# Router logits of a fused attention and mixture-of-experts kernel: router columns stationary, turned rows moving, scores turned back

## Chip, core and metric

The kernel runs on one core of a Trainium2 chip. The metric is device microseconds for one execution of the whole program. Five engines work side by side from their own instruction streams and meet at semaphores: TensorE (PE, with its weight loads shown as PEld), VectorE (DVE), ScalarE (ACT), GpSimd (POOL) and SyncE (SP, which issues most DMAs).

## What is computed

Three stages follow one another; all data are 32-bit floats.

```
xread, sread = two-way attention between x [8,8,512,64] and state [8,8,32,64]
x  = concatenation, as 8 * (512 + 32) = 4352 rows of 512
xn = x / rms(x) * rms_g
x  = (silu(xn @ w_gate) * (xn @ w_val)) @ w_out          # 512 -> 1536 -> 512
keep   = x @ w_skip > 0
logits = x[keep] @ w_gate2                               # 512 -> 8 experts
e      = argmax(logits);  p = softmax(logits)[e]
out[keep] = x + p * (relu(x @ w1[e]) @ w2[e])            # 512 -> 1024 -> 512
```

The change is in the product that gives keep and logits: one matrix `wr` of 512 x 9, the column of `w_skip` and the eight router columns, against every row.

## The kernel before

The first two stages run tile by tile. Tiles t = 0 to 7 have 512 rows (four chunks of 128) and come from one batch each; tile 8 has the 256 rows of the state slots (two chunks). For each tile the hidden dimension of 1536 is cut into 12 blocks f. `up(t, 0, f)` (gate) and `up(t, 1, f)` (value) are 12 matmuls of 512 columns each into the banks `ps_g` and `ps_v`; every product is three passes over a split into a high and a low part. ACT and DVE make the hidden block of it (`gate`: sigmoid on ACT, then a product on DVE; `hidden`: product on DVE, rounding on ACT, remainder on DVE), and `down(t, f)` adds it into the four banks `ps_o[0..3]`, 12 matmuls for a tile of four chunks. The products of `up` may not begin before `ps_g` or `ps_v` is read: `gmul` and `hmul` tell it.

The order on every engine is written out by hand. Between the blocks lie numbered slots, in which the attention of tile t + 1 is done piece by piece (`att`), its first piece in slot 0, which comes after `down(t, 0)`. Slots 0 to 15 hold attention for t below 7; tile 8 uses slots 0 to 7 for the routing of tile 7.

The router of tile t - 1 runs inside `front(t)`, the first blocks of tile t. ACT has copied the rows of tile t - 1 out of `ps_o` to `y` (`rows_out`). PE then does, in this order: `up(t,0,0)`; `rows_turned(t-1)`, 16 transposes of 128 x 128 into `ps_o`; `up(t,1,0)`; `logits(t-1)`, for each of four chunks four matmuls with the turned rows stationary (128 columns) and `wr` moving (9 columns); `up(t,0,1)`; `rank(t-1)`, two small matmuls into `ps_a` that count rows per expert; `up(t,1,1)`; `down(t,0)`; slot 0. A matmul of 32-bit floats that are not split stands in the trace as two passes.

DVE copies the turned rows to SBUF (`turned_copies`, four of 128 x 512), then the logits of each chunk (`route_copies`), and finds the expert of each row in seven small instructions (`route_max`, `route_pick`, `route_mask`; the last writes `oh`, which `rank` reads). After `gate(t,1)` it runs `label`, `rank_totals` and `rank_places`, 14 small instructions that end in `place`, the position of each row in a list sorted by expert. POOL scatters the rows to `sorted_rows` by it.

Three waits tie the routing to the rest. `down(t, 0)` overwrites `ps_o` and waits until the logits of tile t - 1 are copied. `att` for tile n >= 2 begins in slot 0 of tile n - 1 and writes `ps_a`, so PE waits there until `place` of tile n - 2 is done:

```
if n and g == 0:
    pe.wait_ge(xt_lo, k_at(n - 1, KD - 1))
    if n >= 2:
        pe.wait_ge(rt, rt_at(n - 2, "place"))
```

`turn_in(t)`, at the end of a tile, has the same wait. After tile 8 its own router runs with nothing beside it, its rows are scattered, and the third stage (lines from 462 on) begins: rows of one expert at a time, 24 tiles of 128 rows, with weights that SP loads into buffers that earlier stages leave free. Buffer 4 of these loads is `xat`.

Of the kernel before, what the change touches and what calls it, by code (L numbers as in the profile page):

```python
# [13 lines left out]
P = 128  # L14
# [8 lines left out]
def build(nc, x, state, w_gate, w_val, w_out, rms_g, w_skip, w_router, w1, w2, out):  # L23
    B, H, S, DH = x.shape
# [39 lines left out]
    with top:  # L64
        def sem(name):
            return top.enter_context(nc.semaphore(name))

        def sb(stack, name, shape, dt=F32):
            return stack.enter_context(nc.sbuf_tensor(name, shape, dt))
# [36 lines left out]
        def bank(name):  # L106
# [14 lines left out]
        stats = [[sb(mlp, f"st_{what}{i}", [P, w]) for what, w in (("m", CH * HG), ("s", CH * HG), ("t", 4))]  # L121
                 for i in range(2)]
        ss = sb(mlp, "ss", [P, CH + 1])


        early = ExitStack()
# [71 lines left out]
        h_hi_done, h_lo_done = sem("h_hi_done"), sem("h_lo_done")  # L198
        y_cp, out_st, slot8_ld, out_st8 = sem("y_cp"), sem("out_st"), sem("slot8_ld"), sem("out_st8")
        yt_ps, yt_cp, lg_ps = sem("yt_ps"), sem("yt_cp"), sem("lg_ps")  # L200
        rt, rt_pe, rt_act, scatter = sem("rt"), sem("rt_pe"), sem("rt_act"), sem("scatter")

        m_const, m_first, m_tab, m_pad = sem("m_const"), sem("m_first"), sem("m_tab"), sem("m_pad")
# [12 lines left out]
        def chunks_of(t):  # L216
            return CH if t < B else CS
# [19 lines left out]
        def c_at(t, c):  # L237
            return t * CH + c + 1

        def rt_steps(t):  # L240
            chunks = [f"{{}}{c}" for c in range(chunks_of(t))]
            return ([n.format("lg") for n in chunks] + ["max", "z", "pr", "win", "pick", "mk", "oh", "ids"]
                    + (["adv"] if t < B else []) + ["sum", "eps", "rec", "p0"] + [n.format("c") for n in chunks]
                    + ["add", "mul", "at", "off", "place"])

        def rt_at(t, step):
            return t * len(rt_steps(0)) + rt_steps(t).index(step) + 1
# [26 lines left out]
        def pe_program(pe):  # L274
# [99 lines left out]
            def down(t, f):  # L374
                if t == 0:
                    pe.wait_ge(w_lo, blocks_for(2, f))
                pe.wait_ge(h_lo_done, f_at(t, f))
                whi, wlo = (a[:, f, :] for a in wo_s)
                if f == 0 and t:
                    pe.wait_ge(rt, rt_at(t - 1, f"lg{CH - 1}"))  # L380
                for c in range(chunks_of(t)):
                    hhi, hlo = (a[:, f % 2, c * P:(c + 1) * P] for a in h_s)
                    pe.matmul(ps_o[c][:, :], hhi, whi, start=(f == 0), stop=False)  # L383
                    pe.matmul(ps_o[c][:, :], hhi, wlo, start=False, stop=False)  # L384
                    last = pe.matmul(ps_o[c][:, :], hlo, whi, start=False, stop=(f == FC - 1))  # L385
                    if f == FC - 1:
                        last.then_inc(o_done, 1)
                if f < FC - 1:
                    last.then_inc(o_done, 1)

            def rows_turned(t):
                for c in range(chunks_of(t)):
                    pe.wait_ge(y_cp, c_at(t, c))
                    for k in range(KD):
                        last = pe.transpose(ps_o[c][:, k * P:(k + 1) * P], y[:, c, k * P:(k + 1) * P], ident[:, :])
                    last.then_inc(yt_ps, 1)

            def logits(t):
                for c in range(chunks_of(t)):
                    pe.wait_ge(yt_cp, c_at(t, c))  # L400
                    for k in range(KD):
                        last = pe.matmul(ps_o[c][:, 0:1 + E], yts[c][:, k * P:(k + 1) * P], wr[:, k, :],  # L402
                                         start=(k == 0), stop=(k == KD - 1))
                    last.then_inc(lg_ps, 1)

            def rank(t):
                w = chunks_of(t) * E
# [5 lines left out]
            def front(t):  # L413
                up(t, 0, 0)
                if t:
                    rows_turned(t - 1)
                up(t, 1, 0)
                if t:
                    logits(t - 1)
                up(t, 0, 1)  # L420
                if 0 < t < B:
                    rank(t - 1)

            pe.wait_ge(pool_set, N_SET)
            for seg in range(N_SEG):
# [6 lines left out]
            for t in range(T):  # L432
                front(t)
                for f in range(1, FC):
                    if f > 1:
                        up(t, 0, f)
                        for s in slots_after_up(f):
                            slot(t, s)
                    up(t, 1, f)
                    if f < FC - 1:  # L440
                        down(t, f - 1)
                        for s in slots_after_down(f):
                            slot(t, s)
                if t + 1 < B:
                    pe.wait_ge(att_nrm, (t + 1) * (CH + 1) + CH)
                elif t + 1 == B:
                    pe.wait_ge(slot8_ld, 16)
                if t < B:
                    turn_in(t + 1, 0)
                    turn_in(t + 1, 1)  # L450
                down(t, FC - 2)
                if t < B:
                    turn_in(t + 1, 2)
                    turn_in(t + 1, 3)
                down(t, FC - 1)
            rows_turned(B)
            logits(B)
            rank(B)


# [75 lines left out]
        def act_program(act):  # L536
# [93 lines left out]
            def front(t):  # L630
                gate(t, 0)
                hidden(t, 0)
                if 0 < t < B:
                    route_exp(t - 1)
                gate(t, 1)

            for seg in range(N_SEG):
                for g in range(G):
# [107 lines left out]
        def dve_program(dve):  # L746
# [107 lines left out]
                                  ALU.subtract).then_inc(h_lo_done, 1)  # L854

            def turned_copies(t):
                for c in range(chunks_of(t)):
                    dve.wait_ge(yt_ps, c_at(t, c))
                    dve.tensor_copy(yts[c], ps_o[c][:, :]).then_inc(yt_cp, 1)

            def per_row(ap, C):
                return ap.unsqueeze(2).broadcast_to([P, C, E])

            def route_copies(t):
                for c in range(chunks_of(t)):
                    dve.wait_ge(lg_ps, c_at(t, c))
                    dve.tensor_copy(lg[:, c, :], ps_o[c][:, 0:1 + E]).then_inc(rt, 1)

            def route_max(t):
                C = chunks_of(t)  # L870
                sc_logits, z = lg[:, 0:C, 1:], rz[:, 0:C, :]
                dve.wait_ge(rt, rt_at(t, f"lg{C - 1}"))
                dve.tensor_reduce(r1[:, 0:C], sc_logits, AX, ALU.max).then_inc(rt, 1)
                dve.wait_ge(rt, rt_at(t, "max"))
                dve.tensor_tensor(z, sc_logits, per_row(r1[:, 0:C], C), ALU.subtract).then_inc(rt, 1)
# [63 lines left out]
            def front(t):  # L939
                gate(t, 0)  # L940
                if t:
                    turned_copies(t - 1)
                hidden(t, 0)
                if t:
                    route_copies(t - 1)
                    if t < B:
                        route_max(t - 1)
                        route_pick(t - 1)
                        route_mask(t - 1)
                gate(t, 1)  # L950
                if 0 < t < B:
                    label(t - 1)
                    rank_totals(t - 1)
                    rank_places(t - 1)

            def by_row(ap, rows):
                return ap.unsqueeze(1).broadcast_to([P, rows, E])
# [49 lines left out]
            for t in range(T):  # L1007
                front(t)
                for f in range(1, FC):
                    if f > 1:  # L1010
                        gate(t, f)
                        for s in slots_after_up(f):
                            slot(t, s)
                    hidden(t, f)
                    if f < FC - 1:
                        for s in slots_after_down(f):
                            slot(t, s)
                if t < B:
                    for k in range(KD):
                        split_in(t + 1, k)  # L1020
            turned_copies(B)
            route_copies(B)
            route_max(B)
            route_pick(B)
# [213 lines left out]
        def sp_program(sp):  # L1238
# [67 lines left out]
            def load_weights(k, e):  # L1306
                for u in range(NU):
                    if not isinstance(k, int):
                        sp.wait_ge(m_wlo, (k - 1) * NU + u + 1)
                        sp.sem_inc(parked)  # L1310
                    elif u == 5:
                        sp.wait_ge(out_st8, B * 16)
                        sp.wait_ge(m_xa, 16)
                    src, rows = ((w1_rows, D), (w2_rows, FE))[u // (NU // 2)]
                    n_rows = rows * 2 // NU
                    sp.dma_start(
                        raw[u].rearrange("p (k f) -> p k f", k=n_rows // P),
                        src[bass.ds(e * rows + u % (NU // 2) * n_rows, n_rows), :].rearrange(
                            "(k p) f -> p k f", p=P)).then_inc(m_raw[u], 16)
                    if isinstance(k, int) and u == 3:  # L1320
                        store_slot_rows()
# [53 lines left out]
```

## Time and profile before

| | |
|---|---|
| median of 3 timed runs | 1426.82 us (1425.01 to 1427.94) |
| profiled execution, its own time | 1429.77 us |
| its span, first to last instruction | 1427.9 us |
| mean granted TensorE clock over the span | 0.973 of full |
| PE busy | 1368.2 us, 96% of the span |
| DVE busy | 576.4 us, 40% |
| ACT busy | 454.6 us, 32% |

Where a row of the next section is of the page's first part, it gives an engine's busy time, its share of the span and its instructions. The page's slice line gives forty digits, one for each fortieth of the span, in tenths. The chain of waits in order of time gives a start, a duration, and the work on the chain there. A row of the view by stretches gives the stretch, its length, busy time of PE, PEld, DVE, ACT and POOL with instructions started in it, then the granted clock, the DMA share and GB/s. A row of the timeline gives start, duration, engine, line and instruction, and in brackets the idle time before it and who ended it. A row by line gives least, median and greatest duration in ns.

### The profile page before, as it was taken

The numbers are of one execution on the slowest core, as the hardware profiler recorded it, in microseconds if no ns is written. First come the engines' busy times: TensorE is split into PE (matmuls) and PEld (weight loads), VectorE is DVE, ScalarE is ACT, GpSimd is POOL, SyncE is SP. The second block draws the span as 40 slices with busy tenths as digits, with TensorE's granted clock in tenths as the row PEclk, the third lists the DMA queues.
The fourth block names the chain that finished last, engine by engine and source line by source line (L and its number), as shares of the span: only waits on it lengthen the run. The fifth ranks groups of instructions, "written<-read, shape, count | busy, mean of one in ns | idle before, by whom it ended". The sixth has DMA issues, their size and how long they took to land.

```text
span 1427.9 us, 20350 instructions
## 1 busy us (share of the span) xinstructions
PE 1368.2 (96%) x7088; PEld 1148.5 (80%) x7089; DVE 576.4 (40%) x1150; ACT 454.6 (32%) x748; POOL 88.8 (6%) x119
## 2 busy tenths in 40 slices
PE   5699999999999999999999999999996899999996
PEld 4588888888888888888888888888895688888885
DVE  3465334343333334333423433332345622444524
ACT  2444323332332233233323333311222511422322
POOL 0000010001001000100100000010011011111111
PEclk9899999999999999999999999999997899999998
DMA  2332020020002002000200200000034822524520
GB/s 68 102 94 67 2 62 1 1 63 31 0 6 88 0 1 63 31 0 9 85 1 0 63 30 1 27 21 0 30 120 168 311 65 66 170 81 170 176 74 26
DMA packets 72449, 84.80 MB, mean 59 GB/s; under 512 B 43103, under 2 KB 43103, under 8 KB 72384
## 3 DMA queue, kind: packets, MB, share of 16 engines
q1 hardware_dynamic: 62080, 59.83, 13.4%
q0 software_dynamic: 6560, 17.23, 3.5%
q10 hardware_dynamic: 3744, 6.84, 1.7%
q8 instruction: 45, 0.74, 0.2%
q14 instruction: 20, 0.16, 0.0%
HBM read 57.22 MB, written 30.99 MB: 62 GB/s over the span
## 4 chain that ended last, share of the span: by engine, by line
PE 89%; DVE 3%; DMA 3%; issue 2%; ACT 1%; SPq 1%; ACTq 1%; DVEq 0%; POOL 0%; POOLq 0%
PE ps_g L369 7%; PE ps_g L371 7%; PE ps_g L370 7%; PE ps_v L369 6%; PE ps_v L371 6%; PE ps_v L370 6%; PE ps_o L383 6%; PE ps_o L384 6%; PE ps_o L385 6%; PE ps_o L512 3%; PE ps_o L514 2%; PE ps_o L513 2%; PE ps_o L402 2%; PE ps_b L330 2%; PE ps_b L306 2%
## 5 line engine op out<-in xcount | busy, mean ns | idle before, releaser
L845 DVE TENSOR_TENSOR hraw<-ps_g,hraw 128x512 f32<-128x512 f32 (+1 forms) x108 | 71.5, 662 | 328.0 <-ACT hraw L608 328.0
L369 PE MATMUL ps_g<-weights_sb 128*128 128x512 f32 (+1 forms) x432 | 175.2, 406 | 0.9 <-DVE hraw L845 0.9
L369 PE MATMUL ps_v<-weights_sb 128*128 128x512 f32 (+1 forms) x432 | 171.9, 398 | 0.0
L371 PE MATMUL ps_g<-weights_sb 128*128 128x512 f32 (+1 forms) x432 | 168.4, 390 | 0.0
L370 PE MATMUL ps_g<-weights_sb 128*128 128x512 f32 (+1 forms) x432 | 168.0, 389 | 0.0
L371 PE MATMUL ps_v<-weights_sb 128*128 128x512 f32 (+1 forms) x432 | 164.2, 380 | 0.0
L615 ACT ACTIVATE h_hi<-hraw 128x512 fp32r<-128x512 f32 (+1 forms) x108 | 65.7, 608 | 308.5 <-DVE hraw L851 308.5
L370 PE MATMUL ps_v<-weights_sb 128*128 128x512 f32 (+1 forms) x432 | 163.2, 378 | 0.0
L383 PE MATMUL ps_o<-weights_sb,h_hi 128*128 128x512 f32 x408 | 160.4, 393 | 0.0
L385 PE MATMUL ps_o<-weights_sb,h_lo 128*128 128x512 f32 x408 | 159.0, 390 | 0.0
L384 PE MATMUL ps_o<-weights_sb,h_hi 128*128 128x512 f32 x408 | 158.9, 390 | 0.0
L608 ACT ACTIVATE hraw<-ps_g 128x512 f32<-128x512 f32 (+1 forms) x108 | 61.9, 574 | 269.2 <-PE ps_g L371 269.2
L851 DVE TENSOR_TENSOR hraw<-ps_v,hraw 128x512 f32<-128x512 f32 (+1 forms) x108 | 71.2, 660 | 117.4 <-PE ps_v L371 117.3
L853 DVE TENSOR_TENSOR h_lo<-hraw,h_hi 128x512 fp32r<-128x512 f32 (+1 forms) x108 | 71.6, 663 | 72.8 <-ACT h_hi L615 72.8
L369 PEld LDWEIGHTS ps_g<-weights_sb 128*128 128x128 f32 x432 | 84.5, 196 | 16.9 <-DVE hraw L845 1.3
L371 PEld LDWEIGHTS ps_g<-weights_sb 128*128 128x128 f32 x432 | 84.1, 195 | 17.3
L370 PEld LDWEIGHTS ps_g<-weights_sb 128*128 128x128 f32 x432 | 84.5, 196 | 14.4
L371 PEld LDWEIGHTS ps_v<-weights_sb 128*128 128x128 f32 x432 | 81.3, 188 | 16.5
L370 PEld LDWEIGHTS ps_v<-weights_sb 128*128 128x128 f32 x432 | 81.6, 189 | 13.7
L369 PEld LDWEIGHTS ps_v<-weights_sb 128*128 128x128 f32 x432 | 81.4, 188 | 13.1
L385 PEld LDWEIGHTS ps_o<-weights_sb,h_lo 128*128 128x128 f32 x408 | 76.6, 188 | 16.1
L383 PEld LDWEIGHTS ps_o<-weights_sb,h_hi 128*128 128x128 f32 x408 | 76.7, 188 | 15.4 <-DVE h_lo L853 0.5
(241 smaller groups left out, 2101.6 us busy)
## 6 DMA issues: line engine op xcount, KB each, us to landing
raw_sb<-in_moe_w SPq DMA_DIRECT2D x18, 512.0 KB, 4.9
xa<-in_x SPq DMA_DIRECT2D x64, 128.0 KB, 2.2
out<-y SPq DMA_DIRECT2D x8, 1024.0 KB, 4.7
xr<-sorted_rows ACTq DMA_DIRECT2D x26, 257.0 KB, 2.7
sorted_rows<-xres SPq DMA_DIRECT2D x8, 771.0 KB, 6.5
xres<-sorted_rows POOLq DMA_DIRECT2D x24, 257.0 KB, 3.0
y<-in_moe_w SPq DMA_DIRECT2D x12, 512.0 KB, 7.0
y<-in_moe_w_gate SPq DMA_DIRECT2D x12, 256.0 KB, 2.7
```

The lines of the kernel that those rows point to most:

```text
L369: pe.matmul(ps[:, 0:w], whi, xhi, start=(k == 0), stop=False)
L370: pe.matmul(ps[:, 0:w], whi, xlo, start=False, stop=False)
L371: last = pe.matmul(ps[:, 0:w], wlo, xhi, start=False, stop=(k == KD - 1))
L383: pe.matmul(ps_o[c][:, :], hhi, whi, start=(f == 0), stop=False)
L384: pe.matmul(ps_o[c][:, :], hhi, wlo, start=False, stop=False)
L385: last = pe.matmul(ps_o[c][:, :], hlo, whi, start=False, stop=(f == FC - 1))
L512: pe.matmul(ps_y[:, :], ht_s[0][:, f, :], hi, start=(f == 0), stop=False)
L608: act.activation(hraw[:, 0:w], ps_g[:, 0:w], ACT.Sigmoid).then_inc(sig, 1)
L615: act.activation(h_s[0][:, f % 2, 0:w], hraw[:, 0:w], ACT.Copy).then_inc(h_hi_done, 1)
L845: dve.tensor_tensor(hraw[:, 0:w], ps_g[:, 0:w], hraw[:, 0:w], ALU.mult).then_inc(gmul, 1)
L851: dve.tensor_tensor(hraw[:, 0:w], ps_v[:, 0:w], hraw[:, 0:w], ALU.mult).then_inc(hmul, 1)
L853: dve.tensor_tensor(h_s[1][:, f % 2, 0:w], hraw[:, 0:w], h_s[0][:, f % 2, 0:w], ALU.subtract).then_inc(h_lo_done, 1)
```

## The change

The operands of the router product change places. `wr` (9 columns) becomes the stationary operand and 512 turned rows move past it, so four matmuls give the logits of a tile as 9 x 512. For this `rows_turned` fills one bank for each block k of 128 features, in place of one for each chunk, after a wait for all chunks. DVE copies the 9 x 512 to a new buffer `lgt` (`logits_out`), PE turns it back with four transposes of 9 x 128 (`logits_back`, after `up(t,0,1)`), and DVE copies the result, 128 x 36, in one instruction (`route_copies`).

Around it the order changes. On PE, `rank(t-1)` moves from behind `up(t,0,1)` to behind `up(t,1,1)`. On ACT, `gate(t,1)` comes ahead of `route_exp(t-1)`. On DVE, `gate(t,1)` comes ahead of `route_copies` and the seven instructions after it, and `label`, `rank_totals` and `rank_places` come behind `hidden(t,1)`. Tile 8 does `logits_out` and `logits_back` too, and SP holds weight load 4 until the logits of tile 8 exist, since all four turned buffers are now in use there.

```diff
-            return ([n.format("lg") for n in chunks] + ["max", "z", "pr", "win", "pick", "mk", "oh", "ids"]
+            return (["lg", "max", "z", "pr", "win", "pick", "mk", "oh", "ids"]
...
             def rows_turned(t):
+                for k in range(KD):
+                    for c in range(chunks_of(t)):
+                        if k == 0:
+                            pe.wait_ge(y_cp, c_at(t, chunks_of(t) - 1))
+                        last = pe.transpose(ps_o[k][:, c * P:(c + 1) * P], y[:, c, k * P:(k + 1) * P], ident[:, :])
+                    last.then_inc(yt_ps, 1)
+
+            def logits(t):
+                w = chunks_of(t) * P
+                for k in range(KD):
+                    pe.wait_ge(yt_cp, k_at(t, k))
+                    last = pe.matmul(ps_o[0][0:1 + E, 0:w], wr[:, k, :], yts[k][:, 0:w],
+                                     start=(k == 0), stop=(k == KD - 1))
+                last.then_inc(lg_ps, 1)
+
+            def logits_back(t):
+                pe.wait_ge(lgt_cp, t + 1)
                 for c in range(chunks_of(t)):
-                    pe.wait_ge(y_cp, c_at(t, c))
-                    for k in range(KD):
-                        last = pe.transpose(ps_o[c][:, k * P:(k + 1) * P], y[:, c, k * P:(k + 1) * P], ident[:, :])
-                    last.then_inc(yt_ps, 1)
-
-            def logits(t):
-                for c in range(chunks_of(t)):
-                    pe.wait_ge(yt_cp, c_at(t, c))
-                    for k in range(KD):
-                        last = pe.matmul(ps_o[c][:, 0:1 + E], yts[c][:, k * P:(k + 1) * P], wr[:, k, :],
-                                         start=(k == 0), stop=(k == KD - 1))
-                    last.then_inc(lg_ps, 1)
+                    last = pe.transpose(ps_o[1][:, c * (1 + E):(c + 1) * (1 + E)], lgt[:, c * P:(c + 1) * P],
+                                        ident[0:1 + E, 0:1 + E])
+                last.then_inc(lgr_ps, 1)
...
                 up(t, 0, 1)
-                if 0 < t < B:
-                    rank(t - 1)
+                if t:
+                    logits_back(t - 1)
...
                     up(t, 1, f)
+                    if f == 1 and 0 < t < B:
+                        rank(t - 1)
...
             def front(t):
                 gate(t, 0)
                 hidden(t, 0)
+                gate(t, 1)
                 if 0 < t < B:
                     route_exp(t - 1)
-                gate(t, 1)
...
             def turned_copies(t):
-                for c in range(chunks_of(t)):
-                    dve.wait_ge(yt_ps, c_at(t, c))
-                    dve.tensor_copy(yts[c], ps_o[c][:, :]).then_inc(yt_cp, 1)
+                w = chunks_of(t) * P
+                for k in range(KD):
+                    dve.wait_ge(yt_ps, k_at(t, k))
+                    dve.tensor_copy(yts[k][:, 0:w], ps_o[k][:, 0:w]).then_inc(yt_cp, 1)
+
+            def logits_out(t):
+                w = chunks_of(t) * P
+                dve.wait_ge(lg_ps, t + 1)
+                dve.tensor_copy(lgt[:, 0:w], ps_o[0][0:1 + E, 0:w]).then_inc(lgt_cp, 1)
...
             def route_copies(t):
-                for c in range(chunks_of(t)):
-                    dve.wait_ge(lg_ps, c_at(t, c))
-                    dve.tensor_copy(lg[:, c, :], ps_o[c][:, 0:1 + E]).then_inc(rt, 1)
+                C = chunks_of(t)
+                dve.wait_ge(lgr_ps, t + 1)
+                dve.tensor_copy(lg[:, 0:C, :].rearrange("p c e -> p (c e)"),
+                                ps_o[1][:, 0:C * (1 + E)]).then_inc(rt, 1)
...
                     turned_copies(t - 1)
                 hidden(t, 0)
                 if t:
+                    logits_out(t - 1)
+                gate(t, 1)
+                if t:
                     route_copies(t - 1)
                     if t < B:
                         route_max(t - 1)
                         route_pick(t - 1)
                         route_mask(t - 1)
-                gate(t, 1)
-                if 0 < t < B:
-                    label(t - 1)
-                    rank_totals(t - 1)
-                    rank_places(t - 1)
...
                     hidden(t, f)
+                    if f == 1 and 0 < t < B:
+                        label(t - 1)
+                        rank_totals(t - 1)
+                        rank_places(t - 1)
...
+                    elif u == 4:
+                        sp.wait_ge(lg_ps, T)
```

## Rows read from the trace of the kernel before

**Rows 1.** The page: PE's busy time, granted clock in slices, chain of waits by engine.
```profile
PE 1368.2 (96%) x7088; PEld 1148.5 (80%) x7089; DVE 576.4 (40%) x1150; ACT 454.6 (32%) x748; POOL 88.8 (6%) x119
...
PEclk9899999999999999999999999999997899999998
...
PE 89%; DVE 3%; DMA 3%; issue 2%; ACT 1%; SPq 1%; ACTq 1%; DVEq 0%; POOL 0%; POOLq 0%
```

**Rows 2.** Chain of waits in order of time: router transposes of four tiles, two other pieces.
```profile
181.20 1.75 PE ps_o L395 x16
...
482.99 0.86 PE ps_a L337 x4
...
678.84 1.75 PE ps_o L395 x16
683.33 3.48 PE ps_o L402 x32
...
801.23 1.75 PE ps_o L395 x16
...
926.80 1.75 PE ps_o L395 x16
```

**Rows 3.** View by stretches: three tile fronts of 24 us, one stretch of stage three.
```profile
424.00:448.00 24.00, 24.00 (x119) 20.67 (x118) 11.29 (x37) 7.56 (x12) 0.00 (x0) 0.86 0.34 91
...
673.00:697.00 24.00, 24.00 (x139) 20.84 (x138) 12.77 (x39) 9.22 (x14) 1.94 (x2) 1.00 0.37 101
...
921.00:945.00 24.00, 24.00 (x129) 20.68 (x127) 11.57 (x38) 8.80 (x13) 0.69 (x1) 0.93 0.20 66
...
1415.00:1418.00 3.00, 3.00 (x10) 2.36 (x9) 0.00 (x0) 0.00 (x0) 0.59 (x1) 0.62 0.00 0
```

**Rows 4.** Timeline of tile 5's front, from the last logits to slot 0.
```profile
686.84 0.17 DVE L867 COPY lg<-ps_o 128x9 f32<-128x9 f32 x1 [0.73 <-PE ps_o L402]
...
688.37 0.19 DVE L895 TENSOR_TENSOR oh<-oh,mk 128x32 f32<-128x32 f32 x1
...
689.50 0.30 PE L410 MATMUL ps_a<-oh,before 128*128 128x32 f32 x2
...
689.70 0.60 ACT L608 ACTIVATE hraw<-ps_g 128x512 f32<-128x512 f32 x1 [0.69 <-PE ps_g L371]
689.86 0.48 PE L369 MATMUL ps_v<-weights_sb 128*128 128x512 f32 x1
...
690.33 0.69 DVE L845 TENSOR_TENSOR hraw<-ps_g,hraw 128x512 f32<-128x512 f32 x1 [1.77 <-ACT hraw L608]
...
690.94 0.16 DVE L900 CAST y<-row_id 128x4 int32<-128x4 f32 x1
...
692.68 0.39 PE L383 MATMUL ps_o<-weights_sb,h_hi 128*128 128x512 f32 x1
...
693.78 0.16 DVE L937 TENSOR_TENSOR place<-r 128x4 uint32<-128x4 f32 x1
...
693.86 0.69 DVE L851 TENSOR_TENSOR hraw<-ps_v,hraw 128x512 f32<-128x512 f32 x1
...
695.25 0.69 DVE L853 TENSOR_TENSOR h_lo<-hraw,h_hi 128x512 fp32r<-128x512 f32 x1 [0.70 <-ACT h_hi L615]
695.40 0.38 PE L290 MATMUL ps_a<-ident,sd 128*128 128x128 f32 x2
```

**Rows 5.** Timeline of PE near the end: a wait of 2.23 us behind eight transposes.
```profile
1411.20 1.03 PE L501 MATMUL ps_o<-ident,xn 128*128 128x128 f32 x8
1414.47 0.49 PE L512 MATMUL ps_o<-weights_sb,h_hi 128*128 x1 [2.23 <-DVE h_lo L1095]
```

**Rows 6.** By line, start of the program: durations in ns of narrow-stationary passes.
```profile
L330 PE MATMUL ps_b<-xa,xat x32: 219/311/312, 34.1 to 37.1; 128*32 128x64 f32 x32
```

**Rows 7.** Timeline of tile 8's own router: its passes and its last copy.
```profile
1089.73 2.06 PE L402 MATMUL ps_o<-wr,soft 128*128 128x9 f32 x16 [0.17 <-DVE soft L859]
...
1091.83 0.17 DVE L867 COPY lg<-ps_o 128x9 f32<-128x9 f32 x1 [0.83 <-PE ps_o L402]
```

More of the change, by code:

```diff
@@ L123, in build @@
         ss = sb(mlp, "ss", [P, CH + 1])
+        lgt = sb(mlp, "lgt", [1 + E, S])
         early = ExitStack()
@@ L200, in build @@
         yt_ps, yt_cp, lg_ps = sem("yt_ps"), sem("yt_cp"), sem("lg_ps")
+        lgt_cp, lgr_ps = sem("lgt_cp"), sem("lgr_ps")
         rt, rt_pe, rt_act, scatter = sem("rt"), sem("rt_pe"), sem("rt_act"), sem("scatter")
@@ L379, in down @@
                 if f == 0 and t:
-                    pe.wait_ge(rt, rt_at(t - 1, f"lg{CH - 1}"))
+                    pe.wait_ge(rt, rt_at(t - 1, "lg"))
                 for c in range(chunks_of(t)):
@@ L457, in pe_program @@
             logits(B)
+            logits_back(B)
             rank(B)
@@ L871, in route_max @@
                 sc_logits, z = lg[:, 0:C, 1:], rz[:, 0:C, :]
-                dve.wait_ge(rt, rt_at(t, f"lg{C - 1}"))
+                dve.wait_ge(rt, rt_at(t, "lg"))
                 dve.tensor_reduce(r1[:, 0:C], sc_logits, AX, ALU.max).then_inc(rt, 1)
@@ L1021, in dve_program @@
             turned_copies(B)
+            logits_out(B)
             route_copies(B)
```

## The prediction

> **What bounds the kernel now.** I read the page first. PE is busy 96% of the span and holds 89% of the chain of waits, so a PE pass added or taken away in the first two stages counts in full, and DVE and ACT count only where PE waits for them. The slice line of the granted clock drops to 8 in single slices where the tiles change [rows 1]. So I went to the chain in order of time and took the router's transposes as a mark for each tile. From tile 5's mark to tile 6's it is 801.23 − 678.84 = 122.39 us; over six tiles it is 926.80 − 181.20 = 745.60 us, which is 11.26 more than six times 122.39 [rows 2]. The view by stretches says why. Of the eight tile fronts two show a clock of 1.00, four 0.93 and two 0.86; three of these stand in [rows 3], and 122.39 belongs to the one at 1.00. At 0.93 the clock was at 1.2 instead of 2.4 GHz long enough to lose 0.07 × 24 = 1.7 us, at 0.86 twice that. The six tiles hold seven such falls, 11.26 / 7 = 1.6 us each; tile 8's front has none and the one before it, at 921, has one. All eight falls come with the logits: 32 passes of 9 columns, 3.48 us in which PE streams little [rows 2]. They cost 11.3 + 1.6 = 12.9 us. That is what this change can win.
>
> **The logits.** Removed in each tile are 32 passes, 3.48 us [rows 2], 0.109 each. Added are four matmuls of two passes of 512 columns. The nearest row is the attention's 256-column product, four passes in 0.86 us, 0.215 each [rows 2]; twice as many columns, 0.43, times eight is 3.44 us. The product itself gains 0.04 us, which I count as nothing. Bounds: the row gives no reason for less than 3.4; if the clock still fell inside it, a fall's 1.6 us comes on top (a rival below).
>
> **The falls of the clock.** They should go with the narrow passes, as PE now streams 512 columns at a time. The doubt is the stationary side, 9 of 128 columns wide. The nearest row is a product with 32 stationary columns: at the start its passes last 311 ns and then 219, so the clock rose while PE did nothing but these and four transposes before them (its level is read from the durations; the clock column shows no fall there) [rows 6]. A narrow stationary operand did not keep the clock low. I take −12.9 us, with 0 as the other end.
> The Trainium skill speaks against the change here: "TensorEngine Tiling (Array Packing)", section Overview, counts a short stationary side as under-use of the array like a short moving one. No run here shows 9 columns; by that reading the falls would stay and the sum be that of the first rival.
>
> **The scores turned back.** Four transposes; such transposes take 1.75 / 16 = 0.109 us [rows 2]. That is 0.44 us, and 0.10 for the restart of a wide product behind narrow passes (`up` takes 2.82 us behind `rank`, `down` 2.72 behind `up`: 689.86, 692.68, 695.40 in [rows 4]). They stream only 9 columns, so 0.25 is the lower end, 0.7 the upper. Eight times 0.54 is +4.3 us. The copy `logits_out` before them, 0.69 us like other DVE copies of 512, lies under `up(t,0,1)`, which takes 2.8; without this cover it would cost 0.9 per tile. The copies of the turned rows stay four of the same size, under `up(t,1,0)`. `rows_turned` now waits for the last of ACT's four copies, which lies under `up(t,0,0)`. SP's new wait holds weight load 4, which was queued behind eight stores until after these logits anyway; I count 0.
>
> **Rank, moved.** I use tile 5's times as if the logits ended where they did [rows 4]. `up(t,0,1)` ends at 689.50, `logits_back` at 689.94, `up(t,1,1)` at 689.94 + 2.82 = 692.76. DVE's `gate(t,1)` ends at 691.02 as before, and the copy and seven instructions that end in `oh`, which ran from 686.84 to 688.56, 1.72 us, start at 690.94 and end at 692.66. So `rank` finds its input with 0.1 us to spare. Bounds 0 to 0.4 us per tile; I take 0. `rank` takes 0.36 (689.50 to 689.86), `down(t,0)` then 2.82, and PE reaches slot 0 at 695.94.
>
> **Place, moved: the new wait.** In slot 0 PE waits for `place`. Before, it was ready at 693.94, 1.46 us ahead of slot 0 at 695.40 [rows 4]. Now `hidden(t,1)` stands ahead of it on DVE. This can begin only when `up(t,1,1)` is done, plus the hand-over of 0.20 that the sigmoid shows (689.50 to 689.70): 692.96. Its two products with ACT's rounding between them took 693.86 to 695.94, 2.08 us, so DVE is free at 695.04, and `label` may start 0.08 before, as it did at 690.94. From there to the end of `place` it took 3.00 us (690.94 to 693.94). `place` comes at 697.96, and PE waits 697.96 − 695.94 = 2.0 us. Behind PE in slot 0 is the next attention's first piece and then `up(t,0,2)`; nothing else can run. The wait exists for t = 1 to 6: +12.1 us. Bounds 1.7 and 2.4 each, by the hand-overs.
>
> **What the wait does to the clock.** Near the end PE waits 2.23 us behind eight transposes [rows 5], and right after it the clock stands at 0.62 over 3 us [rows 3]. The new wait is slightly shorter, with six transposes behind it. Of the eight fronts with 3.5 us of narrow passes two had no fall, so it is partly chance. I take three falls of six: 3 × 1.6 = +4.8 us, bounds 0 and 9.7.
> The Trainium skill, "TensorE: Matmul & The Clock Gate", Part 4, says that transposes do not count as busy like other matmuls; the trace agrees as far as transposes preceded that fall. By this rule the new gap is 2.6 us and all six fall, 4.8 us more.
>
> **Tile 8's own router.** Nothing covers it. Its 16 passes took 2.06 us and the last copy ended at 1092.00 [rows 7]. Now: eight passes of 256 columns, 1.7 at full clock and 3.4 at half; copy out, two transposes and copy back add about 0.9. Scatter and loads behind it move along. I take +1.5 us, bounds 0.5 and 3.5.
>
> **Sum.** −12.9 + 4.3 + 12.1 + 4.8 + 1.5 = +9.8 us. The profiled execution took 1429.77 us, of which 1427.9 is span; it becomes 1439.6. The median of the timed runs lies 2.95 lower, so 1426.82 + 9.8 = 1436.6 us. A change of 0.2% (2.9 us) is about what a measurement of this kernel can tell from none.
>
> **Rivals.**
> - The clock still falls at the logits: +12.9, 1449.5 us. For it only the 9 columns; against it [rows 6]. 0.11.
> - The waits are there, but PE's clock stays up (at most one fall): 9.8 − 4.8 = +5.0, 1431.8 us. For it, the wait is shorter than the one of [rows 5]. 0.22.
> - Nearly every wait costs a fall: +14.6, 1441.4 us. 0.17.
> - The other side: `place` is no later than slot 0, because DVE's 14 small instructions run in the gap of `hidden(t,1)` or PE is held elsewhere. No wait, no falls: −12.9 + 4.3 + 1.5 = −7.1, 1419.7 us. It decides from a wait under 7.1 / 6 = 1.2 us per tile. DVE's order, written out, speaks against it: `place` would have to come 0.8 us sooner than every row says. 0.07.
> - The change does nothing in sum: waits near 1.5 us without falls, within 2.9 us of before. 0.05.
>
> **Chances.** My case, with two to four falls, has 0.38: 1434 to 1439 us. Together: faster 0.07; same 0.05 and a third of the second rival, 0.12; slower 0.81. The range of 1430 to 1444 leaves out the first and the fourth rival and a little of the second.
>
> **What would show it.** The profile after should have fronts at 1.00 through the logits; one pass of the logits at 0.43 us; an idle time of PE of 2.0 us before the first attention transposes of slot 0, six times, released by DVE's `place`; `rank` with hardly a wait; falls of the clock, if any, behind slot 0; and about 125 us from mark to mark without a fall, 126.5 with one. The prediction is wrong if PE does not wait in slot 0, or if the logits still bring the clock down.

## The result and the profile after

The changed kernel takes 1442.33 us, median of 4 runs (1441.97 to 1442.94), where the one before takes 1426.59 (4 runs): a ratio of 1.0111, 95% interval 1.0094 to 1.0129. It is slower by 15.7 us; 9.8 had been forecast. Timed again in a later set, between the experiments, it gave 1440.99 against 1429.73, a ratio of 1.0087 (1.0053 to 1.0122), or 11.3 us. The profiled execution took 1441.97 us, 1440.4 of it span; that of before took 1429.77 and 1427.9.

The page of the changed kernel, the lines that answer to [rows 1]:

```profile
PE 1365.5 (95%) x6922; PEld 1116.2 (77%) x6923; DVE 579.6 (40%) x1136; ACT 454.4 (32%) x748; POOL 88.8 (6%) x119
...
PEclk8899999999999999999999999999998899999998
...
PE 88%; DMA 3%; DVE 3%; issue 2%; ACT 1%; SPq 1%; ACTq 1%; DVEq 0%; POOL 0%; POOLq 0%
```

Little stands out here: PE is busy 2.7 us less and the span is 12.5 us longer, so the time is in waits of PE. The chain in order of time shows them; L398 is now the line of the router's transposes, L405 that of the logits:

```profile
178.52 1.75 PE ps_o L398 x16
...
684.27 1.75 PE ps_o L398 x16
688.76 3.53 PE ps_o L405 x8
701.79 1.91 issue
...
811.15 1.75 PE ps_o L398 x16
...
936.39 1.75 PE ps_o L398 x16
```

A piece "issue" of 1.9 us follows the logits by 13 us, once in each of tiles 1 to 6. From tile 1's mark to tile 7's it is 757.87 us, 12.27 more than in [rows 2]. From mark to mark it is 126.86, 126.87, 125.28, 126.74, 126.88 and 125.24 us: two sizes, 1.6 apart. The view by stretches (stretch, length, busy time by engine, granted clock, DMA share, GB/s), first over three fronts as in [rows 3], then behind slot 0 of tiles 3 and 5:

```profile
426.00:450.00 24.00, 23.78 (x112) 16.84 (x110) 11.12 (x29) 7.58 (x12) 0.00 (x0) 1.00 0.34 91
...
678.00:702.00 24.00, 23.79 (x112) 16.86 (x110) 11.09 (x29) 7.58 (x12) 0.00 (x0) 1.00 0.34 91
...
930.00:954.00 24.00, 24.00 (x115) 17.37 (x114) 11.01 (x28) 8.71 (x13) 0.00 (x0) 1.00 0.21 66
...
449.00:460.00 11.00, 9.10 (x46) 7.32 (x45) 4.25 (x17) 3.39 (x5) 3.97 (x4) 1.00 0.26 96
...
701.00:712.00 11.00, 9.09 (x39) 7.27 (x38) 3.50 (x15) 2.76 (x4) 3.96 (x4) 0.84 0.25 96
```

All eight fronts hold the full clock through the logits, where before only two did. But in four of the six tiles 1 to 6 (1, 2, 4 and 5) it falls behind slot 0: the clock column gives 0.84 over 11 us, which is 1.8 us lost; by the marks it is 1.6. How the wait arises is read in the timeline of tile 5, beside [rows 4]:

```profile
695.18 0.41 PE L412 MATMUL ps_o<-ident,lgt 9*128 9x9 f32 x4
...
695.92 0.69 DVE L858 TENSOR_TENSOR hraw<-ps_g,hraw 128x512 f32<-128x512 f32 x1 [2.91 <-ACT hraw L621]
...
696.52 0.18 DVE L886 COPY lg<-ps_o 128x36 f32<-128x36 f32 x1
...
698.07 0.19 DVE L915 TENSOR_TENSOR oh<-oh,mk 128x32 f32<-128x32 f32 x1
...
698.39 0.34 PE L420 MATMUL ps_a<-oh,before 128*128 128x32 f32 x2
...
698.59 0.69 DVE L864 TENSOR_TENSOR hraw<-ps_v,hraw 128x512 f32<-128x512 f32 x1 [0.33 <-PE ps_v L373]
...
699.98 0.69 DVE L866 TENSOR_TENSOR h_lo<-hraw,h_hi 128x512 fp32r<-128x512 f32 x1 [0.70 <-ACT h_hi L628]
...
700.59 0.17 DVE L920 CAST y<-row_id 128x4 int32<-128x4 f32 x1
...
703.44 0.16 DVE L957 TENSOR_TENSOR place<-r 128x4 uint32<-128x4 f32 x1
703.70 0.41 PE L292 MATMUL ps_a<-ident,sd 128*128 128x128 f32 x2 [1.91 <-issue]
...
705.16 0.63 PE L372 MATMUL ps_g<-weights_sb 128*128 128x512 f32 x1
```

DVE's `hidden(t,1)` runs from 698.59 to 700.67. The small instructions behind it (15 in the trace; the 14 given above are one short) end with `place` at 703.60, and PE's first transpose of slot 0 starts 0.1 us later, after 1.91 us of idleness. The profile names "issue" as its releaser, not DVE. That it is `place` is read from the order of the two rows, and the experiments below settle it. The last row is at half clock: a product of 512 columns takes 0.63 where [rows 4] have 0.39. The view of waits has all six in one line (total, times, longest):

```profile
PE ps_a L292 <- issue: 11.4, 6, 1.9
```

By marks the 12.5 us between the two spans come from: start to tile 1's mark −2.7 (not of the change: two kernels below with this same start, the half filled and the narrow filled one, reach that mark as late as the kernel before); tiles 1 to 6 +12.3; tile 7 −0.8; tile 8 to its own router +1.3; from there to the first load of stage three +0.2; stage three +2.2.

### The profile page after: what moved, and what is told of

Its sections match the earlier page's. It is cut to its first block, busy times and chain, and to the rows that moved or that the text cites. A ratio compares the mean times of both kernels' runs of the same rounds, so it can differ in the third digit from the quotient of the medians.

```text
span 1440.4 us, 20004 instructions
## 1 busy us (share of the span) xinstructions
PE 1365.5 (95%) x6922; PEld 1116.2 (77%) x6923; DVE 579.6 (40%) x1136; ACT 454.4 (32%) x748; POOL 88.8 (6%) x119
## 4 chain that ended last, share of the span: by engine, by line
PE 88%; DMA 3%; DVE 3%; issue 2%; ACT 1%; SPq 1%; ACTq 1%; DVEq 0%; POOL 0%; POOLq 0%
PE ps_g L371 7%; PE ps_v L371 6%; PE ps_g L373 6%; PE ps_g L372 6%; PE ps_v L373 6%; PE ps_o L385 6%; PE ps_v L372 6%; PE ps_o L387 6%; PE ps_o L386 6%; PE ps_o L525 3%; PE ps_o L527 2%; PE ps_o L526 2%; PE ps_b L332 2%; PE ps_o L405 2%; PE ps_b L308 2%
## 5 line engine op out<-in xcount | busy, mean ns | idle before, releaser
L371 PE MATMUL ps_g<-weights_sb 128*128 128x512 f32 (+1 forms) x432 | 172.9, 400 | 2.1 <-DVE hraw L858 2.1
L373 PE MATMUL ps_g<-weights_sb 128*128 128x512 f32 (+1 forms) x432 | 166.3, 385 | 0.0
L372 PE MATMUL ps_g<-weights_sb 128*128 128x512 f32 (+1 forms) x432 | 165.9, 384 | 0.0
L371 PEld LDWEIGHTS ps_g<-weights_sb 128*128 128x128 f32 x432 | 83.2, 193 | 24.6 <-issue 6.9
L373 PEld LDWEIGHTS ps_g<-weights_sb 128*128 128x128 f32 x432 | 82.8, 192 | 16.7
L372 PEld LDWEIGHTS ps_g<-weights_sb 128*128 128x128 f32 x432 | 83.0, 192 | 14.1
```

The costliest lines, as they stand in the source:

```text
L371: pe.matmul(ps[:, 0:w], whi, xhi, start=(k == 0), stop=False)
L372: pe.matmul(ps[:, 0:w], whi, xlo, start=False, stop=False)
L373: last = pe.matmul(ps[:, 0:w], wlo, xhi, start=False, stop=(k == KD - 1))
```

## The experiments

Marks are the starts of the router's transposes in tiles 1 to 7. Three sets were run, each with the kernel before on its own chip. That took 1429.54 us (22 runs) beside place early, counts copied, order alone and wait filled; 1429.73 (10) beside the swap in the old order, the changed kernel again and the two spreads; 1431.28 (1) beside half filled and narrow filled. Those runs of before spread from 1424.2 to 1435.6 us. Marks of tiles with the same falls agree to 0.15 us or better within one execution, so they say more than a median.

**The place computed early, the swap kept.**

```diff
+                    if f == 1 and 0 < t < B:
+                        label(t - 1)
+                        rank_totals(t - 1)
+                        rank_places(t - 1)
                     hidden(t, f)
-                    if f == 1 and 0 < t < B:
-                        label(t - 1)
-                        rank_totals(t - 1)
-                        rank_places(t - 1)
```

> The changed kernel with label, rank_totals and rank_places back ahead of hidden(t,1) on VectorE; the swap of operands stays. Theory (the loss is the wait for place in slot 0 and the falls of the clock behind it): the six waits of 1.9 us and the four falls of 1.6 us go, 1442.3 - 17.9 = 1424.4 us, no fall at any front, 123.4 us from mark to mark in tiles 1 to 6. Rival (the swap and the turning back cost the time, or the late hidden(t,1) makes a new wait at up(t,1,2)): 1436 us or more, marks 125 us or more apart.

Measured: 1421.79 us (6 runs), ratio to before 0.9940 (0.9916 to 0.9964). The timeline of tile 5 around slot 0:

```profile
687.91 0.16 DVE L957 TENSOR_TENSOR place<-r 128x4 uint32<-128x4 f32 x1
...
688.52 0.38 PE L292 MATMUL ps_a<-ident,sd 128*128 128x128 f32 x2
```

`place` is done at 688.07, 0.45 us before PE arrives, and the row of the transposes shows no idle time. All six marks are 123.18 to 123.20 us apart, so no clock fell. Moving four lines turns the change from a loss into a gain. The 123.19 are also the price of the swap, with `rank` late and nothing waiting: 0.80 us per tile over the 122.39 of a tile of before without a fall [rows 2].

**The place late, but its input copied away.**

```diff
+            def counts_out(t):
+                w = 2 * chunks_of(t) * E
+                dve.wait_ge(rt_pe, t + 1)
+                dve.tensor_copy(rk[:, 0:w], ps_a[:, 0:w]).then_inc(rk_cp, 1)
...
-                            pe.wait_ge(rt, rt_at(n - 2, "place"))
+                            pe.wait_ge(rk_cp, n - 1)
...
+                    if f == 1 and 0 < t < B:
+                        counts_out(t - 1)
                     hidden(t, f)
```

> The changed kernel with the two count tables copied from ps_a to SBUF by VectorE (one copy of 128x64) as soon as rank is done, ahead of hidden(t,1); TensorE in slot 0 waits for that copy alone, place stays where the change put it. Theory (slot 0 waits only because place is read from ps_a late): the wait goes although place is as late as before, 1424.5 us, marks 123.4 us apart. Rival (late place itself is what costs, through the scatter or the rows): 1440 us or more.

1421.75 us (8 runs), ratio 0.9949 (0.9928 to 0.9970), marks 123.18 to 123.20. Tile 5 around slot 0:

```profile
688.50 0.38 PE L293 MATMUL ps_a<-ident,sd 128*128 128x128 f32 x2
...
690.86 0.16 DVE L964 TENSOR_TENSOR place<-r 128x4 uint32<-128x4 f32 x1
```

`place` now ends 2.5 us after PE has begun slot 0. A late `place` costs nothing; holding `ps_a` for it does.

**The order alone, with the old operands.**

```diff
                 up(t, 0, 1)
-                if 0 < t < B:
-                    rank(t - 1)
...
                     up(t, 1, f)
+                    if f == 1 and 0 < t < B:
+                        rank(t - 1)
...
                     hidden(t, f)
+                    if f == 1 and 0 < t < B:
+                        label(t - 1)
+                        rank_totals(t - 1)
+                        rank_places(t - 1)
```

> The kernel before with the change's moves alone: rank behind up(t,1,1) and label, rank_totals, rank_places behind hidden(t,1). The router product keeps its old operands. Theory: the wait in slot 0 comes all the same, about 1.9 us six times, with some falls of the clock behind it, while the falls at the logits stay: 1426.6 + 11.5 + 0.6 + 3 to 10, about 1445 us. Rival (the moves cost little, the swap costs the time): below 1431 us.

1439.78 us (7 runs), ratio 1.0066 (1.0039 to 1.0092). PE waits in slot 0 six times, 12.2 us in all, 2.3 at most. The marks are 126.12 to 126.48 apart, 127.75 once: 122.39, plus about 2.1 for the wait, plus a fall of 1.6, twice as long in tile 1. The view by stretches of tile 4, logits first, slot 0 last:

```profile
553.00:570.00 17.00, 17.00 (x101) 14.93 (x100) 7.68 (x20) 7.62 (x11) 0.00 (x0) 0.95 0.48 129
570.00:577.00 7.00, 7.00 (x31) 5.80 (x30) 2.34 (x6) 1.23 (x2) 0.00 (x0) 0.89 0.00 0
577.00:586.00 9.00, 7.03 (x37) 5.64 (x36) 3.52 (x15) 1.47 (x3) 3.97 (x4) 1.00 0.26 96
```

So the wait comes from the order and the falls at the logits from the old operands, each without the other. Expected was 1445; here no clock fell behind any of the six waits, although these take 1.97 us five times and 2.3 once, where the changed kernel's take 1.9. In tile 4 PE stands idle from 577.8, some 6 us after the clock had come back.

**The wait filled.** Eight products of 512 columns, whose result is overwritten, stand in the wait of slot 0.

```diff
             def slot(t, s):
+                if 0 < t < B - 1 and s == 0:
+                    pe.wait_ge(gmul, f_at(t, 1))
+                    for _ in range(8):
+                        pe.matmul(ps_g[:, :], wg_s[0][:, 0, 0:P], xt_s[0][:, 0, :], start=True, stop=True)
```

> The changed kernel with eight extra products of 512 columns (their result is not used) put into the wait in slot 0 of tiles 1 to 6. Theory (falls of the clock behind slot 0 come from TensorE's idle time there): no fall behind slot 0, place as late as before, so 1442.3 - 6.4 = 1436 us, marks 125.3 us apart in all six tiles. Rival (falls come from something else, such as the transposes of slot 0 or the narrow passes before): falls stay, 1442 us.

1434.69 us (10 runs), ratio 1.0037 (1.0020 to 1.0054); all six marks 125.24 to 125.29 apart.

```profile
696.80 1.98 PE L347 MATMUL ps_g<-weights_sb 128*128 128x512 f32 x8
698.87 0.41 PE L292 MATMUL ps_a<-ident,sd 128*128 128x128 f32 x2
```

`place` is as late as ever, eight useless products cost nothing, and no clock falls. So the falls behind slot 0 go when PE's idleness there is filled, and the two sizes of mark, 125.25 and 126.85, are tiles without and with a fall.

**Half filled, and filled with narrow passes.** Four products in place of eight; then eight unsplit products of nine columns, 16 narrow passes.

```diff
-                    for _ in range(8):
+                    for _ in range(4):
```

> The changed kernel with four extra products of 512 columns in the wait of slot 0 in place of eight, so that TensorE is idle there for about 1.0 us. Theory (a fall needs a long idle stretch): no fall behind slot 0, all six marks 125.25 us apart, as with eight products. Rival (any idle time can bring a fall): some marks at 126.85.

```diff
-                        pe.matmul(ps_g[:, :], wg_s[0][:, 0, 0:P], xt_s[0][:, 0, :], start=True, stop=True)
+                        pe.matmul(ps_g[:, 0:1 + E], ident[:, :], wr[:, 0, :], start=True, stop=True)
```

> The changed kernel with eight extra unsplit products of nine columns (16 narrow passes of 0.109 us, their result is not used) in the wait of slot 0, so that TensorE is never idle there for more than 0.3 us but streams next to nothing. Theory (narrow moving passes bring the clock down as idle time does): falls as in the changed kernel, four of six marks or more at 126.85 us, the others at 125.25. Rival (only idle time counts): all six at 125.25.

One profiled run each, 1437.29 and 1437.13 us. Half filled: PE idle six times for 1.0 us, marks 125.25 to 125.28, no fall, as expected. Filled with narrow passes:

```profile
699.84 1.85 PE L347 MATMUL ps_g<-wr,ident 128*128 128x9 f32 x16
701.90 0.41 PE L292 MATMUL ps_a<-ident,sd 128*128 128x128 f32 x2 [0.21 <-issue]
```

Here the theory missed: marks 125.25 to 125.28, no fall in six. In this execution 1.9 us of narrow passes did not bring the clock down where 1.9 us of idleness did four times in six; 3.5 us of them, at the logits of before, did [rows 3].

**The swap in the old order.** `rank` right behind `logits_back`, everything up to `rank_places` ahead of `hidden(t,1)`, ACT as before (the moves of the diff undone on three engines; on PE:)

```diff
                 if t:
                     logits_back(t - 1)
+                if 0 < t < B:
+                    rank(t - 1)
...
-                    if f == 1 and 0 < t < B:
-                        rank(t - 1)
```

> The changed kernel with the order of before on all three engines: rank right behind logits_back, route_copies to rank_places ahead of hidden(t,1). The swap alone, its moves undone. Theory: rank now waits for oh, about 2.3 us in tiles 1 to 7, in place of the wait in slot 0; with some falls behind it about 1442 us (1436 to 1448), marks 125.5 us apart without a fall and 127 with one. Rival (the old order was free and all loss came from the moves): 1422 us as with place early.

1446.76 us (4 runs), ratio 1.0117 (1.0083 to 1.0151); the costliest of all. The view of waits:

```profile
PE ps_a L420 <- DVE oh L915: 14.9, 9, 1.8
```

Two of the nine waits, 2.1 us, are tile 8's own router; the other seven, in tiles 1 to 7, are (14.9 − 2.1)/7 = 1.8 us each, and marks are 124.98, four of 126.60 to 126.63, and 128.12: none, one and two falls on top of 123.19 + 1.8. Six of the seven waits have the fall right behind them: in tile 5 the wait ends at 699.67 and the granted clock is 0.72 from 699 to 705. With DVE's old order the swap does need `rank` later. It does not need `place` later.

**The changed kernel again**, as it is, beside these.

> The changed kernel as it is, timed on the chip of these runs and beside the others. Theory: about 20 us over the kernel with place early, 1442 us; four of six waits with a fall behind them, or as chance has it.

1440.99 us (4 runs). Marks 126.84, 126.84, 125.24, 126.84, 126.85, 125.25: in another execution, falls in the same four tiles.

**The old operands, the narrow passes spread.** Nothing is swapped. The chunks of the logits stand between the quarters of `up(t,0,1)`, `rank` in the middle of `up(t,1,1)`.

```diff
                 up(t, 1, 0)
                 if t:
-                    logits(t - 1)
-                up(t, 0, 1)
-                if 0 < t < B:
-                    rank(t - 1)
+                    logits(t - 1, [0])
+                up(t, 0, 1, (lambda c: logits(t - 1, [c])) if t else None)
...
-                    up(t, 1, f)
+                    up(t, 1, f, (lambda k: rank(t - 1) if k == 2 else None) if f == 1 and 0 < t < B else None)
```

> The kernel before with its old operands (turned rows stationary, nine columns moving), but the narrow passes spread: the four chunks of the logits stand between the quarters of up(t,0,1), rank stands in the middle of up(t,1,1). Nothing is turned back. Theory (falls come from one long stretch of narrow passes): no fall, marks 122.8 us apart, about 10 us below before and 3 below the kernel with place early, 1419 us where before is 1429.5. Rival (the share of narrow passes counts, however they lie, or narrow moving passes as such): falls stay, 1429 us.

1417.93 us (5 runs), ratio 0.9919 (0.9889 to 0.9950): the lowest median of all, though the interval overlaps that of place early. Tile 5 in the chain:

```profile
671.17 1.75 PE ps_o L397 x16
675.66 0.79 PE ps_o L404 x8
677.24 0.79 PE ps_o L404 x8
678.82 0.79 PE ps_o L404 x8
680.40 0.79 PE ps_o L404 x8
...
793.60 1.75 PE ps_o L397 x16
```

All marks are 122.43 to 122.47 apart, so no clock falls in tiles 1 to 6, and the view by stretches shows none in tile 7; against the marks of [rows 2] the spreading costs 0.05 us per tile. In tile 8's front the clock does fall, where it did not before:

```profile
1023.00:1047.00 24.00, 23.65 (x164) 22.27 (x164) 9.46 (x41) 6.42 (x12) 0.45 (x1) 0.93 0.00 1
```

There the wide products have 256 columns in place of 512: between two chunks of 0.79 us lie 0.46 us of them, where in tile 5 it is 0.79. Whether that is the reason was not tried.

**The same, spread wider:** chunks 0 and 2 in the middle of `up(t,1,0)` and `up(t,0,1)`, 1 and 3 behind them, `rank` behind three quarters of `up(t,1,1)`.

```diff
-                up(t, 1, 0)
-                if t:
-                    logits(t - 1, [0])
-                up(t, 0, 1, (lambda c: logits(t - 1, [c])) if t else None)
+                up(t, 1, 0, (lambda k: logits(t - 1, [0]) if k == 2 else None) if 0 < t < B else None)
+                if t:
+                    logits(t - 1, [1] if t < B else [0, 1])
+                up(t, 0, 1, (lambda k: logits(t - 1, [2]) if k == 2 else None) if t else None)
+                if t:
+                    logits(t - 1, [3])
```

> As the tight spread, but with more wide products between the chunks: chunk 0 in the middle of up(t,1,0), 1 behind it, 2 in the middle of up(t,0,1), 3 behind it, rank behind three quarters of up(t,1,1). Theory: no fall, marks 122.8 us apart, 1419 us where before is 1429.5. If the share of narrow passes counts, this one has no falls where the tight one has some. Rival (narrow moving passes as such bring the clock down): 1429 us.

1420.22 us (6 runs), ratio 0.9929 (0.9905 to 0.9953). No fall in tiles 1 to 7 either, and again one in tile 8's front (0.86 over 1026 to 1050). But the last chunk comes later, so `place` does too: PE waits 0.5 us in slot 0 in each of six tiles, and the marks are 123.16 to 123.20 apart.

## Why the prediction was right

The direction, the wait that takes back the gain and its place were as forecast, and the time lies in the range. Term by term, against the profile of the changed kernel:

- Falls at the logits, −12.9: right. No front has one. The order alone keeps them, the swap alone removes them, so of the parts of the change it is the operands. The first rival, a clock held low by nine stationary columns, is refuted: 1.00 in eight of eight fronts. The Trainium skill, "TensorEngine Tiling (Array Packing)", section Overview, counts a short stationary side as under-use; whatever it means for the array, the clock measured here did not fall for it.
- The logits at 3.44: 3.53 in the chain.
- Turning back, +0.54 per tile: too small. Four transposes take 0.34 (695.18 to the next product at 695.52), and the swap costs 0.80. Most of the rest lies in the wide products around them: in tile 5 with place early, `up(t,1,0)`, `up(t,0,1)`, `up(t,1,1)` and `down(t,0)` take 2.91, 2.96, 2.87 and 2.85 us, where before they take 2.82, 2.85, 2.82 and 2.72; the prediction counted 0.10 for all of that. Over tiles 1 to 7 it is 1.8 us more.
- `rank` without a wait: right; 698.26 ends `oh`, 698.39 starts `rank`.
- The wait for `place`, 2.0 six times: right, 1.9 of idleness and 2.06 by marks (125.25 against 123.19). Taking away either end of it, the late `place` or the hold on `ps_a`, removes it.
- Falls behind the wait, three of six: four, 6.4 in place of 4.8 us. That they hang on the idleness is shown by filling it: no fall in 18 waits filled or half filled, against eight in twelve of the changed kernel over two executions. But idleness of that length is not enough, since the order-only kernel's six waits had none; that the count came near three is partly luck. The Trainium skill, "TensorE: Matmul & The Clock Gate", Part 4, does not count transposes as busy in the way of other matmuls; that all six would then fall was the prediction's own step, and two did not.
- Tile 8's own router, +1.5: too large. Its mark is about 0.6 later for the wait on both copies (PE idle 0.69 before it, where before it had 0.08), and from it to the first load of stage three it is 0.2 longer, 0.8 together.
- The other side, no wait in slot 0: this is what the kernel with place early does. Its ratio to before, 0.9940, stands against 1.0087 and 1.0111 of the changed kernel, and its marks show no falls, as that rival had it. The stated range leaves out the fifth rival, too, which the prediction does not say.

The forecast +9.8 lies below the 15.7 of the first pair of medians and near the 11.3 of the second. The missing part is not one step. 1.6 us are the fourth fall and 1.8 the higher price of the swap. The rest lies where the change does nothing and where executions differ: from the first load of stage three to the end the changed kernel took 327.3 us in one profile and 320.9 in the other, and the kernel before 325.1. By stretches, the two of the changed kernel:

```profile
1113.10:1440.40 327.30, 306.06 (x1444) 252.44 (x1444) 136.36 (x184) 97.48 (x141) 38.04 (x48) 0.96 0.38 126
...
1113.30:1434.20 320.90, 302.09 (x1444) 249.49 (x1444) 136.35 (x184) 97.33 (x141) 38.04 (x48) 0.97 0.38 128
```

The same 1444 passes keep PE busy 4.0 us longer in the first; from 1116 to 1140 its granted clock is 0.69 against 0.83. Another 2.1 us are waits for the first rows, 14.1 against 12.0. Why they differ was not tried.

## What to carry to other kernels

Before moving small work behind a large instruction on one engine, list which buffer it still holds and who needs that buffer next; here 15 small instructions on an engine that is 40% busy held a bank, and the engine that sets the time waited. When narrow passes bring the clock down, spreading them between wide ones can cost less than making them wide: 0.05 us per tile against 0.80 here, in tiles with 512 columns. In tile 8, where the wide products have 256, the clock fell all the same. Where medians of one kernel differ by 10 us, compare marks inside the trace.

## What was not expected of the hardware

- 1.85 us of narrow passes behind `down` left the clock at full in six of six tiles, where 1.9 us of idleness brought it down in four of six; PE was shown as busy in the first and not in the second. That suggests that narrow passes do not weigh like idleness. One execution does not show it, as six idle waits of the order-only kernel had no fall either.
- Falls repeat: two executions had them behind the same four waits of six. And the six waits of 2.0 to 2.3 us in the order-only kernel, which come some 6 us after the clock has come back from a fall at the logits, had none. Which wait costs a fall looks like a matter of its position in time, not of its length alone; this was seen, not tried.
